# Thresholded attention before two dense layers: two query units at a time on TensorE and VectorE

**Trace summary.** How to read it: one execution, slowest core, us unless ns; L and a number is a source line. 1 busy time by engine, 2 the same in 40 slices (tenths; PEclk the granted TensorE clock), 3 DMA queues, 4 the chain that set the end, 5 groups by cost and what they waited for, 6 DMA issues and landing times.

```text
span 1095.4 us, 23756 instructions
## 1 busy us (share of the span) xinstructions
PE 1079.9 (99%) x8896; PEld 906.2 (83%) x8896; DVE 592.0 (54%) x1235; ACT 524.3 (48%) x961; POOL 442.6 (40%) x472
## 2 busy tenths in 40 slices
PE   7999999999999999999999999999999999999998
PEld 4666666666679999888899988899988889988897
DVE  5888888888864434534534545733543533543311
ACT  5777777777764434433433544533332332432322
POOL 3666556566653444343435345222121222212222
PEclk9999999999999999999999999999999999999999
DMA  6755756566577876785786698774474564555261
GB/s 173 212 175 176 208 160 192 170 207 196 152 245 282 286 277 235 267 306 195 265 307 233 222 372 287 238 273 168 169 271 144 200 234 180 183 212 202 88 220 58
DMA packets 82006, 236.72 MB, mean 216 GB/s; under 512 B 7424, under 2 KB 11520, under 8 KB 79872
## 3 DMA queue, kind: packets, MB, share of 16 engines
q1 hardware_dynamic: 81920, 235.56, 63.1%
HBM read 187.83 MB, written 47.71 MB: 215 GB/s over the span
## 4 chain that ended last, share of the span: by engine, by line
PE 88%; DVE 5%; ACT 4%; issue 2%; SPq 0%; DMA 0%; DVEq 0%; ACTq 0%
PE h_ps L683 29%; PE y_ps L733 18%; PE y_ps L737 18%; PE turned L651 5%; PE scores L632 5%; PE turned L612 5%; PE h_ps L710 4%; DVE probs L1015 4%; ACT expo L843 2%; PE turned L605 1%; PE scores L626 1%; ACT probsT L860 1%; ACT slot L910 0%; DVE probs L1006 0%; PE turned L616 0%
## 5 line engine op out<-in xcount | busy, mean ns | idle before, releaser
L580 POOL TENSOR_TENSOR g_lo<-g,g_hi 128x512 fp32r<-128x512 f32 (+1 forms) x160 | 186.8, 1189 | 510.3 <-ACT g_hi L935 510.3
L683 PEld LDWEIGHTS h_ps<-x_ops,slot 128*128 128x128 f32 x2688 | 339.0, 191 | 11.4
L683 PE MATMUL h_ps<-x_ops,slot 128*128 128x256 f32 x2688 | 342.1, 283 | 0.0
L1015 DVE SCALAR_TENSOR_TENSOR probs<-probs,thresh,expo 128x576 f32<-128x576 f32 x144 | 135.8, 943 | 18.6 <-ACT expo L843 16.9
L529 POOL TENSOR_TENSOR thresh<-neg_max,consts 128x1 f32<-128x1 f32 x144 | 87.8, 610 | 99.8 <-DVE probs L1006 99.8
L843 ACT ACTIVATE expo<-probs,neg_max 128x576 f32<-128x576 f32 x144 | 111.3, 773 | 33.2 <-DVE probs L1015 24.6
L733 PE MATMUL y_ps<-g_hi,wout_lo 128*128 128x512 f32 (+1 forms) x320 | 119.4, 373 | 0.0
L733 PE MATMUL y_ps<-g_hi,wout_hi 128*128 128x512 f32 (+1 forms) x320 | 119.4, 373 | 0.0
L733 PE MATMUL y_ps<-g_lo,wout_hi 128*128 128x512 f32 (+1 forms) x320 | 119.1, 372 | 0.0
L1006 DVE TENSOR_SCALAR_CACHE_REDUCE probs<-scores,consts 128x576 f32<-128x576 f32 x144 | 116.3, 808 | 0.8 <-issue 0.3
L860 ACT ACTIVATE probsT<-turned 128x512 f32<-128x512 f32 (+1 forms) x144 | 93.8, 652 | 44.6 <-PE turned L616 15.8
(11 more groups left out here) (89 smaller groups left out, 1343.8 us busy)
## 6 DMA issues: line engine op xcount, KB each, us to landing
slot<-ws SPq DMA_DIRECT2D x80, 1024.0 KB, 5.3
slot<-ws SPq DMA_DIRECT2D x64, 768.0 KB, 6.8
ws<-slot SPq DMA_DIRECT2D x16, 1024.0 KB, 5.2
ws<-prep SPq DMA_DIRECT2D x16, 1024.0 KB, 9.4
v_nat<-v_dram SPq DMA_DIRECT2D x16, 520.0 KB, 5.3
w_block<-w_in_dram SPq DMA_DIRECT2D x32, 256.0 KB, 5.4
wout_raw<-w_out_dram SPq DMA_DIRECT2D x32, 256.0 KB, 4.8
x_raw<-kT_dram SPq DMA_DIRECT2D x32, 144.0 KB, 4.6
```

The costliest lines, as they stand in the source:

```text
L580: pool.tensor_tensor(g_lo[:, q % 2, fi, 0:width], g[:, fi, 0:width], g_hi[:, q % 2, fi, 0:width].bitcast(F32), ALU.subtract).then_inc(g_lo ...
L683: last = pe.matmul(h_ps[:, bank, 0:HALF_T], slot[:, q % 3, wp, a, kb * P:(kb + 1) * P], x_ops[:, b, xp, kb * HALF_T:(kb + 1) * HALF_T], st ...
L1015: dve.scalar_tensor_tensor(p, p, thresh[:, side:side + 1], expo[:], ALU.is_le, ALU.mult).then_inc(masked, 1)
```

**Old kernel.**

| what | before |
|---|---|
| time, median of 3 (lowest to highest) | 1098.14 us (1097.58 to 1098.17) |
| profiled execution: its time, its span | 1097.18 us, 1095.4 us |
| busy TensorE / weight loads | 1079.9 (99%) / 906.2 us (83%) |
| busy VectorE / ScalarE / GpSimd | 592.0 (54%) / 524.3 (48%) / 442.6 us (40%) |
| granted TensorE clock | 1.00 |
| 20 to 345 us (attention): TensorE, loads, VectorE, ScalarE, GpSimd | 321.21, 226.36, 268.07, 237.55, 195.23 of 325 us |
| DMA share of that stretch | 0.64 |

**Computes.**

```python
scores = scale * np.matmul(q, k.transpose(0, 1, 3, 2))
thresh = np.max(scores, axis=-1, keepdims=True) - tau
scores = np.where(scores >= thresh, scores, -1000000000.0)
scores = scores - np.max(scores, axis=-1, keepdims=True)
attn = np.exp(scores)
attn = attn / (np.sum(attn, axis=-1, keepdims=True) + 1e-09)
x = np.matmul(attn, v)          # then (2304, 512)
h = x @ w_in;  x = (h * np.clip(h + 3, 0, 6) / 6) @ w_out
h = x @ w2_in; out = (h - np.tanh(h)) @ w2_out
```

**Modification.** Steps of one unit become 5 rounds, four of two units and one of one unit in a pair. In round `r` TensorE turns units `2r-2` and `2r-1`, makes scores of `2r+2` and `2r+3`, then multiplies `2r-2` and `2r-1` with V. VectorE takes units `2r+2` and `2r+3`, masks the first, copies O, and masks the second. `expo` gets a second buffer. GpSimd makes the first threshold, waits for the first mask before the second threshold, and does its other work behind the last mask of the round. The finished O of a pair is turned two pairs later, at round 0, into `turned_a` and a new `turned_x`, and its store moves accordingly.

```diff
+ROUNDS = 5
+HI_ROUNDS, OUT_HI_ROUND = (1, 2), 3
+LAST_HI_ROUNDS, X_HI_ROUNDS, LAST_OUT_HI_ROUND = (1, 1), (2, 3), 4
+SUM_ROUND, NORM_ROUND, LAST_NORM_ROUND = 0, 1, 2
+LO_ROUNDS, OUT_LO_ROUND = (2, 3), 4
+LAST_LO_ROUNDS, X_LO_ROUNDS = (1, 2), (3, 4)
+PEELED = 4
...
-            expo = sb("expo", [P, SEQ])
+            expo = sb("expo", [P, 2, SEQ])
...
+        def scored_in(r, last):
+
+            units = (2 * r + 2, 2 * r + 3) if r < ROUNDS - 1 else (2 * r + 2,)
+            return tuple(u for u in units if u < UNITS or not last)
+
+        def turned_in(r, first):
+
+            if r == 0:
+                return () if first else (-1,)
+            return (2 * r - 2, 2 * r - 1)
...
-                pool.wait_ge(s_taken, unit + 1)
-                if not (isinstance(unit, int) and unit < 2):
-                    pool.wait_ge(masked, unit - 1)
                 pool.tensor_tensor(thresh[:, side:side + 1], neg_max[:, side:side + 1], tau_abs, ALU.add
                                    ).then_inc(thresh_ready, 1)
 
+            def thresholds(i, par, units):
+
+                for n, w in enumerate(units):
+                    unit = UNITS * i + w
+                    pool.wait_ge(s_taken, unit + 1)
+                    pool.wait_ge(masked, unit if n else unit - 1)
+                    threshold(unit, (par + w) % 2)
...
-                for w in range(STEPS):
-                    if not (last and w == STEPS - 1):
-                        threshold(UNITS * i + w + 1, (par + w + 1) % 2)
-                    if w == SUM_STEP:
-                        behind_mask(w)
+                for r in range(ROUNDS):
+                    units = scored_in(r, last)
+                    thresholds(i, par, units)
+                    if units:
+                        pool.wait_ge(masked, UNITS * i + units[-1] + 1)
+                    if r == SUM_ROUND:
                         sum_pair(pool, i, raw, 2 * (i - par))
-                    if w == NORM_STEP and not first:
-                        behind_mask(w)
+                    lo_rounds = LAST_LO_ROUNDS if last else LO_ROUNDS
+                    if r in lo_rounds:
+                        split_half(i, raw, lo, hi, lo_rounds.index(r))
+                    if r == (LAST_NORM_ROUND if last else NORM_ROUND) and not first:
                         normalize(i - 1, 1 - par)
-                    lo_steps = LAST_LO_STEPS if last else LO_STEPS
-                    if w in lo_steps:
-                        behind_mask(w)
-                        split_half(i, raw, lo, hi, lo_steps.index(w))
-                    if last and w in X_LO_STEPS:
-                        behind_mask(w)
-                        split_x(X_LO_STEPS.index(w))
-                    if w == (LAST_OUT_LO_STEP if last else OUT_LO_STEP):
-                        behind_mask(w)
+                    if last and r in X_LO_ROUNDS:
+                        split_x(X_LO_ROUNDS.index(r))
+                    if r == OUT_LO_ROUND:
                         split_w1_out(i, par)
...
-                    def scores_ahead():
-                        if last and w >= STEPS - LEAD:
-                            return
-                        if w + LEAD >= UNITS:
-                            head = w + LEAD - UNITS
-                            pe.wait_ge(qk_loaded[1 - par][head], 32 * (i + par) + 64)
-                        if w + LEAD != TAIL_UNIT:
-                            pe.wait_ge(s_taken, UNITS * i + w + LEAD - 1)
-                        if w + LEAD < UNITS:
-                            score(w + LEAD, par, par)
+                for r in range(ROUNDS):
+                    units = turned_in(r, first)
+                    for n, u in enumerate(units):
+                        pe.wait_ge(masked, UNITS * i + u + 1)
+                        if r == 1 and n == 0 and not (isinstance(i, int) and i < 2):
+                            pe.wait_ge(x_written, i - 1)
+                        if n == 1 and TAIL_UNIT in scored_in(r, last):
+                            pe.wait_ge(s_taken, UNITS * i + TAIL_UNIT - 1)
+                        turn_probs(within(par, u)[0])
+                    if r == 0 and not (isinstance(i, int) and i < 2):
+                        pe.wait_ge(o_normed, i - 1)
+                        turn_o(par)
+                    for u in scored_in(r, last):
+                        if u >= UNITS:
+                            pe.wait_ge(qk_loaded[1 - par][u - UNITS], 32 * (i + par) + 64)
+                        if u != TAIL_UNIT:
+                            pe.wait_ge(s_taken, UNITS * i + u - 1)
+                        if u < UNITS:
+                            score(u, par, par)
                         else:
-                            score(w + LEAD - UNITS, 1 - par, 1 - par)
-
-                    if w + LEAD != TAIL_UNIT:
-                        scores_ahead()
-                    if w == X_STEP and not first:
-                        pe.wait_ge(o_normed, i)
-                        pe.wait_ge(probsT_ready, UNITS * i + X_STEP - 1)
-                        turn_o(1 - par)
-                    if not (first and w == 0):
-                        j, t_unit = unit_before(i, w - 1)
-                        pe.wait_ge(masked, UNITS * j + t_unit + 1)
-                        if w == X_STEP + 1 and not first:
-                            pe.wait_ge(x_written, i)
-                        if t_unit == TAIL_UNIT:
-                            pe.wait_ge(probsT_ready, UNITS * j + TAIL_UNIT)
-                        if w + LEAD == TAIL_UNIT:
-                            pe.wait_ge(s_taken, UNITS * i + w + LEAD - 1)
-                        turn_probs(t_unit)
-                    if w + LEAD == TAIL_UNIT:
-                        scores_ahead()
-                    if not (first and w < 2):
-                        j, v_unit = unit_before(i, w - 2)
-                        v_par = par if w >= 2 else 1 - par
-                        pe.wait_ge(probsT_ready, UNITS * j + v_unit + 1)
-                        if v_unit == 0:
-                            pe.wait_ge(v_loaded[v_par], 8 * (j - v_par) + 16)
-                        if v_unit % 2 == 0:
-                            out_left(j, v_unit)
-                        times_v(v_unit, (par + w) % 2, v_par)
+                            score(u - UNITS, 1 - par, 1 - par)
+                    for u in units:
+                        w, side = within(par, u)
+                        v_par = par if u >= 0 else 1 - par
+                        pe.wait_ge(probsT_ready, UNITS * i + u + 1)
+                        if u == 0:
+                            pe.wait_ge(v_loaded[par], 8 * (i - par) + 16)
+                        if w % 2 == 0:
+                            out_left(i if u >= 0 else i - 1, w)
+                        times_v(w, side, v_par)
...
-                    act.wait_ge(masked, unit)
-                act.activation(expo[:], probs_at(w, 0, SEQ), ACT.Exp, bias=neg_max[:, side:side + 1],
+                    act.wait_ge(masked, unit - 1)
+                act.activation(expo[:, side], probs_at(w, 0, SEQ), ACT.Exp, bias=neg_max[:, side:side + 1],
                                scale=-1.0).then_inc(exp_done, 1)
...
-                for w in range(STEPS):
-                    if w == X_STEP and not first:
-                        take_x(i - 1, 1 - par)
-                    if not (first and w == 0):
-                        take_probsT(UNITS * i + w - 1, (w - 1) % UNITS, (par + w - 1) % 2, first and w < 3)
-                    if not (last and w == STEPS - 1):
-                        exponentiate(UNITS * i + w + 1, (w + 1) % UNITS, (par + w + 1) % 2)
-                    if w in HI_STEPS:
-                        n = HI_STEPS.index(w)
-                        round_half(i, par == 0, slot[:, 1 + par, 0, 0:4, :], n, 2)
-                    if w == OUT_HI_STEP:
+                for r in range(ROUNDS):
+                    for u in turned_in(r, first):
+                        w, side = within(par, u)
+                        if u < 0 and not (isinstance(i, int) and i < 2):
+                            act.wait_ge(x_turned, i - 1)
+                        take_probsT(UNITS * i + u, w, side, first and u < 2)
+                    if r == 0 and not (isinstance(i, int) and i < 2):
+                        take_x(i - 2, par)
+                    for u in scored_in(r, last):
+                        exponentiate(UNITS * i + u, *within(par, u))
+                    hi_rounds = LAST_HI_ROUNDS if last else HI_ROUNDS
+                    for n in range(2):
+                        if r == hi_rounds[n]:
+                            round_half(i, par == 0, slot[:, 1 + par, 0, 0:4, :], n, 2)
+                    if last and r in X_HI_ROUNDS:
+                        round_x(0, X_HI_ROUNDS.index(r))
+                    if r == (LAST_OUT_HI_ROUND if last else OUT_HI_ROUND):
                         round_w1_out(i, par)
...
-                    dve.wait_ge(probs_turned, unit - 2)
```

(158 more changed lines are left out.)

**Outcome.** Faster: a run takes 1.1% less time than it did.

The changed kernel takes 1085.24 us (median of 4 runs, 1085.22 to 1085.29) against 1097.86 us of the kernel before, a ratio of 0.9886 with a 95% interval of 0.9869 to 0.9903: 12.6 us faster. Its profiled execution has a span of 1083.4 us against 1095.4 us, at a granted clock of 1.00. The dense layers are as long as before and begin earlier: the first `y_ps` matmul starts at 317.69 us, where it started at 329.67 us. So all of the gain lies ahead of it, in attention.

What follows compares the result with a forecast made beforehand. VectorE was to set the pace of attention: 14.6, 2.5 and 0.6 us make 17.7 us a pair against 19.4, 27 us over 16 pairs, less 5. So 1098 less 22 gives 1076 us, range 1061 to 1091 us.

Steps and rivals of the forecast that it cites:

- TensorE's switches: In attention, halving TensorE's changes between scores, turnings and P times V saves some 0.25 us a unit, needing 17 us a pair.
- VectorE sets the pace afterwards: In attention after the change, VectorE needs 17.7 us a pair of heads against 19.4 us before; TensorE would need 17 us.
- Masks and thresholds no longer collide: VectorE's masks all come near 0.81 us; GpSimd's thresholds show 0.19 us when they get through, 0.70 us when meeting a mask.
- The way to a slower kernel: Thresholds of 0.70 us even undisturbed: 4.4 us a round, 20.7 us a pair, near 1118 us; chance of slower by over 0.2%: 0.12.
- the round of one unit: VectorE's round in a pair where exponent and mask follow the take openly, put at 2.5 us.
- a round of two units: On VectorE: two takes 1.64, two masks 1.62, threshold with two handovers 0.4, together 3.65 us; four rounds 14.6 us.
- the last copies and inverses: VectorE's remaining work in a pair of heads, put at 0.6 us.
- the 5 us set aside for start, end and handovers: Taken off the 27 us that 16 pairs would gain in attention, leaving 22 us.

**Why the prediction was right, and where its sum was off.**

The forecast was 1076 us, within 1061 to 1091 us, and faster; 1085.24 us was measured. Of the 22 us forecast, 12.6 us came.

**The main cause was as told: TensorE's switches.** The prediction read the pace of attention before from the standing weight loads at TensorE's switches between scores, turnings and P times V, and said that doing two units at a time halves them, for about 0.25 us a unit. Measured: the same matmuls of two units fell from 4.11 to 3.61 us, 0.25 us a unit. With all masks cut to half their columns, so that VectorE is out of the way, the kernel before took 1093.0 us and the changed kernel 1068.35 us: TensorE's pair of heads fell from 19.06 to 17.5 us, with 15 switches in it where there were 27. In the kernel before that cut alone was worth 4.8 us, though it shortened a mask by 0.39 us, more than the 0.15 us that the change did; so in the old order shorter masks could hardly have brought more than 4.8 of the 12.6 us, and the rest needs the new order of TensorE's work. And with that order alone broken up again, all else of the change kept, the changed kernel took 1104.82 us where it took 1085.24 us: without the order in twos the rest of the change does not gain, it loses 7 us against before. That broken-up order is not the old order to the letter: in it P times V also waits for ScalarE's copies. So 19.6 us is the worth of the order within the new kernel, not a clean share of the 12.6 us.

**VectorE sets the pace afterwards: right.** Masks cut to half their columns made the kernel before 4.8 us faster and the changed kernel 16.9 us. Before, VectorE's time was nearly free (4.8 of 56 us saved on it reached the end); after, it is what the end waits for, until TensorE is the limit again. This is also where the rest of TensorE's gain went: with VectorE relieved, the new order needs 17.5 us a pair of heads (17 us were forecast), but the changed kernel takes 18.57 us.

**Masks and thresholds no longer collide: right, and of little worth alone.** Masks were to come to 0.81 us and measured 813 ns (960 ns before); thresholds were to take 0.19 us, and their median is 189 ns (704 ns before). The way to a slower kernel, thresholds of 0.70 us even when undisturbed, did not happen. But with short masks and TensorE's order broken up the kernel was slower than before, so this part is not what made it faster; it keeps VectorE's new chain short.

**The step that was mis-sized: the round of one unit.** The sum gave VectorE 3.65 us for a round of two units, 2.5 us for the round of one, and 0.6 us for the last copies and inverses, 17.7 us a pair. The rounds of two behind the first measured 3.65 to 3.72 us. The first round of a pair, which holds the last copies, took 4.17 us (takes at 215.38 and 219.55 us), where 3.65 + 0.6 was forecast. The round of one took 3.36 us, 0.86 us too much; over 16 pairs that is 14 us, of which the 5 us set aside for start, end and handovers cover a part, and 9 us are left, the miss. That cover is luck: start and end took almost nothing, for 16 pairs shorter by 0.81 us make 13.0 us, and 12.6 us came. Of the 3.36 us, take, exponent and mask make 2.47 us (from 212.02 to 214.49 us), as forecast. Behind them lie two things that the sum did not have: the copy of O, 0.28 us, and the wait for scores, 0.61 us. That wait did not come from VectorE: ScalarE's 0.61 us rounding of the output weights stood ahead of its copies of the turned blocks, P times V waited for them, and the next scores stand behind P times V in TensorE's order. With this rounding one round later the kernel took 1078.88 us and the waits for scores were gone. The prediction had put TensorE and VectorE side by side as two sums and taken the larger; it did not follow what one does to the other through ScalarE.

**What to carry to other kernels.**

Where TensorE goes in turn through work of different tile shapes, look at the gaps between its weight loads at each change of shape, and count them: doing two units of each kind before the next halves them, for the price of more buffers. Then sum the engine that comes second, since the gain ends there: here TensorE could have gone from 19.4 to 17.5 us a pair, and 0.8 of these 1.9 us came through. And before trusting such a sum, follow each engine's order of work once around the loop; a task of 0.61 us that is nobody's bottleneck cost 6.4 us because it stood in front of one that was waited for.

**What the runs showed of the hardware.**

- A change between the three shapes of matmul (weights of 64x128 for scores, 128x128 for turning, 128x64 for P times V) shows in most places as 0.17 us in which no weight is loaded; at some changes from P times V to scores it is 0.07 us, and behind scores 0.39 us, in part of which their matmuls still run. Turning a block of P and turning O, different work in one shape, follow each other without such a gap (loads from 250.72 to 250.86 us and from 250.83 us in the changed kernel). The same matmuls with three changes fewer took 3.61 us instead of 4.11 us, 0.17 us each; over whole pairs with masks halved, 17.5 us instead of 19.06 us for 15 changes instead of 27 make 0.13 us each. The granted clock was 1.00 in all of these, so it is no matter of the clock. The Trainium skill, "TensorEngine Tiling (Array Packing)", section "Key Properties", says that changing the tiling mode drains TensorE; the trace agrees with its gaps of 0.17 us.
- A threshold over 128x1 elements took 0.70 us when a mask was running, and ended as the mask ended; it took 0.19 us alone. GpSimd's work did not get slower in proportion: it waited for the whole of the mask. The Trainium skill, "SBUF — State Buffer", section "Who interferes with whom", says that a VectorE instruction with two inputs in SBUF, as the mask is, contends with a GpSimd instruction that reads SBUF, and that the ports they share are an exclusive lock; the trace agrees, with these numbers.
- TensorE set the pace of attention before while its weight loads were busy for 199 of 297 us (from 20 to 317 us), 67%, and its matmuls for 293 us. The time of the drains shows in neither share as such: the matmuls' modelled ends cover it, and among the loads it is idle time that no other engine ended ("issue").
